# An attention and two-layer feed-forward kernel: x rests moved across segment changes, the last g tile of layer 2 later, the last output tile in two halves

### What is the reference?

```python
kv = np.einsum('bhsd,bhse->bhde', k, v)
out = np.einsum('bhsd,bhde->bhse', q, kv)
rms = np.sqrt(np.mean(out * out, axis=-1, keepdims=True) + 1e-06)
x = (out / rms * g_norm).transpose(0, 2, 1, 3).reshape(2304, 512)
h = x @ w_in                      # 512 x 2048
x = (h * (1 / (1 + np.exp(-h)))) @ w_out    # 2048 x 512
y = ((x @ w_a) * (x @ w_b)) @ w_out2        # 512 x 1536, twice, and 1536 x 512
```

### Which lines change?

Rests 2 and 3 leave the end of a segment's last pair: rest 2 goes ahead of that pair's first product sum, and rest 3 into the first pair of the next segment (in the change into the last segment the rests stay 0 to 3 and 4 to 5). In the last two pairs of the first segment the half sums for x are computed one slot earlier. The fourth operand of the first segment (`first_round(4)` and its half rests) is rounded and rested later, in pair 2. In layer 2 the rounding and the rest of g's tile 3 go from the end of a pair into the next one. The last tile of the output is computed, added and stored in two halves of 256 columns, in the two banks.

```diff
+        def last_quarter(half, c):
+            dst, src = half_tile(GROUPS - 1, TOK_TILES - 1, half)
+            cols = slice(c * (D // 2), (c + 1) * (D // 2))
+            return dst[:, cols], src[:, cols]
+        def last_bank(c):
+            return BANK_D + (tile_turn[DOWN0[-1] - 1] + c) % 2
...
@@ SyncE, end (ScalarE's queue has the same for the other half of the partitions)
-            for j in range(TOK_TILES):
+            for j in range(TOK_TILES - 1):
                 sp.wait_ge(flushed, down0(PAIR0[-1] - 1) + j + 1)
                 sp.dma_start(*half_tile(1, j, 0)).then_inc(stored, 16)
+            for c in range(2):
+                sp.wait_ge(flushed, DOWN0[-1] + c)
+                sp.dma_start(*last_quarter(0, c)).then_inc(stored, 16)
...
@@ TensorE, the last tile
+            def last_down(c):
+                pp, j, cols = PAIR0[-1] - 1, TOK_TILES - 1, slice(c * (D // 2), (c + 1) * (D // 2))
+                bank = last_bank(c)
+                wait_turn(bank)
+                dst = ps[:, bank, 0:D // 2]
+                for f in range(2):
+                    hi, lo = token_tile(g_hi, pp, f, j), token_tile(g_lo, pp, f, j)
+                    pe.matmul(dst, hi, d_hi[:, pp % 2, f, cols], start=(f == 0), stop=False)
+                    pe.matmul(dst, hi, d_lo[:, pp % 2, f, cols], start=False, stop=False)
+                    mm = pe.matmul(dst, lo, d_hi[:, pp % 2, f, cols], start=False, stop=(f == 1))
+                mm.then_inc(down, 1)
...
@@ ScalarE
                 g_round(1, 2)
-                first_round(4)
             def layer1(pp):
...
                 if pp > 2:
                     g_round(pp - 1, 3)
+                else:
+                    first_round(4)
...
             def layer2(pp):
                 part(ua, 0)
-                if pp == PAIR0[2]:
-                    g_round(pp - 1, 3)
+                g_round(pp - 1, 3)
...
                 next_round(pp, 5)
-                g_round(pp, 3)
...
@@ VectorE
                 if pp == PAIR0[seg]:
-                    x_rest(seg, DVE_RESTS[1][4 + n])
+                    x_rest(seg, n)
+            def last_flush(c):
+                t = DOWN0[-1] - 1
+                at = (TOK_TILES - 1) * D + c * (D // 2)
+                dst = xy[:, GROUPS - 1, at:at + D // 2]
+                dve.wait_ge(down, t + 1 + c)
+                nc.vector.tensor_tensor(dst, dst, ps[:, last_bank(c), 0:D // 2], ALU.add).then_inc(flushed, 1)
@@ layer1
                 flush(0, 1)
                 if pp > 2:
                     g_rest(pp - 1, 3)
-                late_rest(pp, 0)
-                if pp == 2:
-                    half_rest(4, 0)
-                if pp == 7:
-                    x_half(2, 1)
+                late_rest(pp, 3)
+                if pp in (6, 7):
+                    x_half(2, pp - 6)
...
                 flush(2, 4)
-                late_rest(pp, 1)
+                late_rest(pp, 4)
                 if pp == 2:
-                    half_rest(4, 1)
+                    half_rest(4, 0)
                 next_rest(pp, 0)
                 if pp in (6, 7):
-                    x_half(*((2, 0), (4, 1))[pp - 6])
+                    x_half(4, pp - 6)
...
                 flush(5, 7)
+                late_rest(pp, 5)
+                if pp == 2:
+                    half_rest(4, 1)
                 next_rest(pp, 1)
-                if pp == 6:
-                    x_half(4, 0)
                 norm(at + 3)
                 attend(at + 3)
+                next_rest(pp, 2)
                 add(u, 0, both(BANK_B))
...
                 silu(pp, 3)
-                next_rest(pp, 2)
-                next_rest(pp, 3)
...
@@ layer2_after_1
                 flush(0, 0)
                 g_rest(pp - 1, 3)
-                late_rest(pp, 0)
+                late_rest(pp, 3)
                 flush(1, 2)
-                late_rest(pp, 1)
+                late_rest(pp, 4)
                 flush(3, 4)
                 add(ua, 0, halves(held[:, 0, :]))
+                late_rest(pp, 5)
                 flush(5, 6)
...
                 gate(pp, 3)
-                g_rest(pp, 3)
@@ layer2
                 flush2(pp - 1, 0)
-                late_rest(pp, 0)
+                g_rest(pp - 1, 3)
+                late_rest(pp, 4)
                 flush2(pp - 1, 1)
-                late_rest(pp, 1)
+                late_rest(pp, 5)
...
                 flush2(pp - 1, 8)
-                g_rest(pp, 3)
                 next_rest(pp, 3)
@@ VectorE, end
+            g_rest(PAIR0[-1] - 1, 3)
-            for j in range(TOK_TILES):
+            for j in range(TOK_TILES - 1):
                 flush2(PAIR0[-1] - 1, j)
+            for c in range(2):
+                last_flush(c)
```

More of the change, by code:

```diff
@@ L469, in _ @@
                             sp.dma_start(*half_tile(0, j, half)).then_inc(stored, 16)
-            for j in range(TOK_TILES):
+            for j in range(TOK_TILES - 1):
                 sp.wait_ge(flushed, down0(PAIR0[-1] - 1) + j + 1)
                 sp.dma_start(*half_tile(1, j, 0)).then_inc(stored, 16)
-            sp.wait_ge(stored, 16 * 2 * GROUPS * TOK_TILES)
+            for c in range(2):
+                sp.wait_ge(flushed, DOWN0[-1] + c)
+                sp.dma_start(*last_quarter(0, c)).then_inc(stored, 16)
+            sp.wait_ge(stored, 16 * (2 * GROUPS * TOK_TILES + 2))
         @block.gpsimd
@@ L957, in _ @@
                     layer2(pp)
-            for j in range(TOK_TILES):
+            for j in range(TOK_TILES - 1):
                 down2(PAIR0[-1] - 1, j)
+            for c in range(2):
+                last_down(c)
         @block.scalar
@@ L1229, in _ @@
                     layer2(pp)
-            for j in range(TOK_TILES):
+            g_round(PAIR0[-1] - 1, 3)
+            for j in range(TOK_TILES - 1):
                 act.wait_ge(flushed, down0(PAIR0[-1] - 1) + j + 1)
                 nc.scalar.dma_start(*half_tile(1, j, 1)).then_inc(stored, 16)
+            for c in range(2):
+                act.wait_ge(flushed, DOWN0[-1] + c)
+                nc.scalar.dma_start(*last_quarter(1, c)).then_inc(stored, 16)
         @block.vector
```

### Where does the old version spend its time?

One profiled execution on the slowest core, in us unless ns is written; L12 is line 12 of the kernel. 1 busy time (PEld: TensorE's weight loads), 2 busy tenths in 40 slices (PEclk: granted clock), 3 DMA queues, 4 the chain that ended last, 5 costly groups with the idle time before them and its releaser, 6 DMA issues.

```text
span 885.1 us, 17050 instructions
## 1 busy us (share of the span) xinstructions
PE 867.4 (98%) x6626; PEld 823.6 (93%) x6626; DVE 515.2 (58%) x816; ACT 279.9 (32%) x467; POOL 607.7 (69%) x889
## 2 busy tenths in 40 slices
PE   7999999999999999999989999999999999999998
PEld 7799899999989999999989899999999999999996
DVE  2657656757786666565775354463574553644536
ACT  2864534534533232222531221122152212212210
POOL 1666545556557777766668697887989876877760
PEclk9999999999999999999999999999999999999999
DMA  9865123111011011111101012011110340210104
GB/s 263 189 153 103 51 64 67 49 49 49 25 48 48 26 48 49 49 48 49 49 25 49 24 52 69 24 49 49 48 49 24 114 114 24 71 45 29 48 26 107
DMA packets 47102, 55.62 MB, mean 63 GB/s; under 512 B 11952, under 2 KB 32432, under 8 KB 47024
## 3 DMA queue, kind: packets, MB, share of 16 engines
q1 hardware_dynamic: 44304, 49.55, 20.4%
q10 hardware_dynamic: 2720, 4.98, 1.9%
HBM read 49.81 MB, written 4.72 MB: 62 GB/s over the span
## 4 chain that ended last, share of the span: by engine, by line
PE 91%; DVE 5%; DMA 1%; issue 1%; ACT 1%; SPq 1%; POOL 0%; DVEq 0%; ACTq 0%
PE ps L740 46%; PE ps L810 8%; PE ps L811 7%; PE ps L812 7%; PE ps L832 5%; PE ps L834 5%; PE ps L833 5%; PE ps L757 3%; PE ps L700 2%; DMA kvq<-in_q_dram 1%; DVE x_lo L1324 1%; PE ps L710 1%; PE ps L674 1%; PE ps L688 1%; DVE g_lo L1373 1%
## 5 line engine op out<-in xcount | busy, mean ns | idle before, releaser
L740 PE MATMUL ps<-x_hi,w_hi 128*128 128x288 f32 x1064 | 229.6, 297 | 1.5 <-ACT kept L1067 0.8
L740 PE MATMUL ps<-x_lo,w_hi 128*128 128x288 f32 x1064 | 228.0, 296 | 0.0
L740 PE MATMUL ps<-x_hi,w_lo 128*128 128x288 f32 x1064 | 227.0, 295 | 0.0
L740 PEld LDWEIGHTS ps<-x_hi,w_hi 128*128 128x128 f32 x1064 | 174.8, 188 | 13.2 <-issue 4.6
L740 PEld LDWEIGHTS ps<-x_hi,w_lo 128*128 128x128 f32 x1064 | 171.7, 189 | 0.0
L740 PEld LDWEIGHTS ps<-x_lo,w_hi 128*128 128x128 f32 x1064 | 170.3, 188 | 0.0
L1067 ACT COPY kept<-ps 128x576 f32<-128x576 f32 x114 | 73.2, 642 | 272.6 <-PE ps L740 272.0
L810 PE MATMUL ps<-g_hi,d_hi 128*128 128x288 f32 x512 | 153.7, 300 | 5.3 <-DVE xy L1387 4.1
L491 POOL TENSOR_SCALAR w_hi<-wt 128x256 fp32r<-128x256 f32 x152 | 68.9, 453 | 126.5 <-PE ps L740 119.9
L1387 DVE TENSOR_TENSOR xy<-xy,ps 128x288 f32<-128x288 f32 x224 | 101.0, 453 | 88.6 <-PE ps L812 87.4
L811 PE MATMUL ps<-g_lo,d_hi 128*128 128x288 f32 x512 | 150.8, 295 | 0.0
(11 more groups left out here) (102 smaller groups left out, 1223.3 us busy)
## 6 DMA issues: line engine op xcount, KB each, us to landing
raw<-in_moe_w_out_dram SPq DMA_DIRECT2D x28, 512.0 KB, 3.8
raw<-in_moe_w_in_dram SPq DMA_DIRECT2D x15, 512.0 KB, 3.6
raw<-in_moe_w_a_dram SPq DMA_DIRECT2D x12, 512.0 KB, 3.6
raw<-in_moe_w_b_dram SPq DMA_DIRECT2D x12, 512.0 KB, 3.5
kvq<-in_k_dram SPq DMA_DIRECT2D x12, 288.0 KB, 4.8
kvq<-in_v_dram SPq DMA_DIRECT2D x12, 288.0 KB, 5.8
out_dram<-xy SPq DMA_DIRECT2D x27, 128.0 KB, 2.4
kvq<-in_q_dram SPq DMA_DIRECT2D x16, 144.0 KB, 6.2
```

The costliest lines, as they stand in the source:

```text
L740: mm = pe.matmul(ps[:, bank + s, 0:PART], w, x[:, n, c, s * PART:(s + 1) * PART], start=(begins and first), stop=last, skip_group_check=no ...
```

### How fast was the old version?

| what | value |
|---|---|
| median of three runs | 887.79 us (886.97 to 888.91) |
| the profiled execution | 886.97 us, span 885.1 us |
| TensorE matmuls busy | 867.4 us, 98% of the span |
| VectorE busy | 515.2 us, 58% |
| GpSimd busy | 607.7 us, 69% |
| ScalarE busy | 279.9 us, 32% |
| granted TensorE clock | full speed in all 40 slices |
| 12 matmuls of a step, away from waits | 1.59 to 1.60 us |
| one tile of layer 1, by the distance of two additions | 0.8 us |

### Did it help?

Faster: a run takes 0.76% less time than it did.

| | before | after |
|---|---|---|
| median | 887.63 us (4 runs, 886.97 to 888.91) | 880.70 us (4 runs, 880.28 to 881.70) |
| the profiled execution, span | 886.97 us, 885.1 us | 881.70 us, 879.9 us |
| TensorE matmuls busy | 867.4 us | 867.1 us |

The ratio is 0.9924 with a 95% interval of 0.9911 to 0.9936. The time fell by 6.9 us, where 884.1 us and a range from 882.8 us were forecast: the direction is right, the gain almost twice as large. On another chip the same kernel took 880.76 us against 887.76 us, a ratio of 0.9914 (0.9895 to 0.9934).

A forecast was written before the change was run, and what follows sets the result against it. TensorE was taken to bound the kernel; gains of 1.6 us twice, 0.3 us at the last change and 0.2 to 0.4 us at the tail made about 3.8 of 887.8 us, so 884.1 us, range 882.8 to 886.2.

The forecast's parts named there:

- The bound: Whole kernel: TensorE is busy for 867.4 of 885.1 us, so only its idle time and the tail can be won.
- everything outside the first two changes and the tail: Only the change into the last segment was counted: 0.3 us, from the last g tile's copy no longer preceding ScalarE's first part.
- The last g tile of layer 2: Change into the last segment: its copy no longer stands before ScalarE's first part, 0.3 us gained.
- The first two segment changes: TensorE's waits of 2.0 and 2.1 us for PSUM banks shrink to 0.3 to 0.4 us each, 3.2 us gained together.
- the step that rest 2, at about 1.6 us, would fit just within TensorE's step: Segment's last pair: rest 2 delays bank additions by about 1.6 us, just within TensorE's 1.6 us before it wants that bank.
- The tail: After the last matmul: halved addition about 0.42 us, not 0.69, bank perhaps 0.1 us late, store's fixed time unchanged; 0.2 to 0.4 us gained.
- The way to the other side: Rest 2 and the fuller first pair delay additions at all three changes, 1 to 1.5 us of new waits each, ending at 888.5 us.

### Why was the prediction right in direction and wrong in size?

The prediction said 884.1 us and the kernel takes 880.7 us: 6.9 us gained, where 3.8 us were forecast. The main cause of the gain is that TensorE no longer waits at ten places where a long instruction of VectorE or ScalarE stood in front of a short one that frees a PSUM bank. The prediction saw the largest of them, at the two segment changes, and priced nearly all the others at nothing: with the rests alone moved the kernel gained 3.0 us (885.0 against 888.0 us), and the other parts, each alone, account for the remainder.

- **The bound.** That TensorE bounds the kernel, and only its idle time and the tail can be won, was right. Its busy time is 867.4 us before and 867.1 us after.
- **The step that failed: everything outside the first two changes and the tail was put at 0.3 us.** It was 3.6 us. The fourth operand of the first segment, rounded in pair 2 and not at the end of pair 1, gives 1.05 us: a cast of 1.16 us on ScalarE stood in front of a copy that frees a bank. The half sums of pair 6, one slot earlier, give 0.9 us: a sum of 1.55 us held up the additions that free the bank of a transposition. The prediction has no term for either. The last g tile of layer 2 was forecast at 0.3 us, at the last change alone, and gives 1.7 us at four places (0.81, 0.37, 0.52 and 0.36 us, less 0.35 us): the same cast stands at the end of every pair, and at the start of pairs 17, 20, 22 and 26 it was late enough to matter. At the last change itself it gives only 0.17 us, as TensorE waits for GpSimd's rest of the seventh operand 12 us later. Three lines of TensorE's waits before (total, times, longest) have most of these, one for each part:

```profile
PE ps L810 <- ACT o_sb L976: 0.9, 1, 0.9
PE ps L740 <- ACT kept L1067: 0.8, 2, 0.6
PE ps L710 <- DVE xy L1387: 0.7, 1, 0.7
```

- **The first two segment changes, forecast -3.2 us.** The sum was nearly right, by two errors that cancel, which is luck. Forecast was that 1.6 us of the 2.0 us of waiting would go at each change and 0.3 to 0.4 us stay. In fact all went: in the 12 us behind each change TensorE is busy for all 12, and its matmuls start 2.4 and 2.5 us earlier. Rest 3 had been costed at up to 1.89 us, its duration at the old place, where an instruction of GpSimd overlapped it; at the new one GpSimd has nothing under way when it starts, and it takes 1.35 us. On the other side stands the step that rest 2, at about 1.6 us, would fit just within TensorE's step. Moved right behind rest 1 it meets GpSimd's subtraction for the down weights, the two rests take up to 4.51 us and not 2.7 us, and TensorE waits 0.6 and 1.3 us at tile 10 of the pair, which wants the bank of tile 8. What failed was the duration and not the count of the order: with that subtraction cut to 8 columns the two rests took 2.69 us in pair 7 and the wait there was gone, and the two new waits shrank by 0.74 and 1.12 us. The trace before already had rest 1 at 2.15 us in that place. The net of the changes is 2.7 us by the start times of the matmuls.
- **The tail, forecast -0.2 to -0.4 us.** The number came out, 0.28 us, but not by the way that was forecast, and this is luck too. Forecast was an addition shorter by 0.27 us, a bank 0.1 us late, and a store with the same time behind it. The addition of 256 columns did take 0.42 us, but the bank came 0.27 us late, and the last addition ended 0.13 us later than before, counted from the last matmul of the tile before. What was won lies behind it: from its end to the end of the span it is 2.64 us, where it was 3.05 us.
- **The way to the other side.** New waits did appear, as that sentence had it, 0.8 and 1.5 us by the start times, but in the last pairs of two segments and not at all three changes. They cost 2.3 us, and the gain was large enough to bear them. Moving rest 2 six additions later removes both and puts one of 0.7 us in their place, 1.6 us less by the start times; that kernel took 879.23 us against 880.76 us for the change as it is, on one chip.

The medians over all runs could not have settled this: most single parts are worth 0.1% with an interval as wide. The start times can, where the five parts alone make 6.6 us and the whole change 6.6 us, and so can the medians of the runs at a mean granted clock of 0.999 or more, where the parts make 6.5 us and the whole change 6.8 us.

### What carries over to other kernels?

When one engine is busy for 98% of the span, list every wait of it over the whole span, however small, and give each part of a change the one that it could end: here ten waits, 0.4 to 1.5 us each by the start times, made 9.0 us, 1.0% of the time, and new ones took back 2.7 us of it. Ask of each long instruction which short one stands behind it in the same queue and frees a buffer, and whether the two can change places; then look for the wait that the long one makes where it now stands. Place long SBUF to SBUF work of VectorE where GpSimd waits for others: take its duration from a row where it was undisturbed, and ask what will run beside it at the new place. Before small differences of time are compared, sort the runs by their granted clock.

### What did the runs show of the hardware that was not expected?

- VectorE and GpSimd hold each other up for whole instructions, and the profile counts that as busy time. A GpSimd subtraction of 8 columns took 0.37 us for two when alone and 2.57 us for two under two rests of VectorE; a rest of 1.35 us took 2.44 us beside GpSimd's subtraction of 512 columns, which itself went from 1.29 to 2.41 us. It is not always VectorE that pays: with rest 2 moved behind additions 10 and 11, a rest that started at 651.48 us, 0.04 us ahead of a GpSimd instruction, took its usual 1.34 us, and GpSimd's, which takes 0.74 us alone, took 1.90 us.
- Executions differ in their first 40 us (against one execution of the kernel after, the aligned starts of its variants stood between -2.0 and +2.8 us there), and then two executions of one kernel keep step to within 0.1 us for 840 us. So a difference of 0.3 us behind that point can be read from two traces, while most times of one kernel lie 1 to 3 us apart. In part it goes with the granted clock: in the profiled execution of the kernel after its mean was 0.93 over the first 24 us, and 1.00 in that of the kernel before, and 31 runs of the kernel before fall into 16 at a mean clock of 0.999 or more (median 887.25 us) and 15 below (888.79 us).
- A last store released 0.3 us earlier did not end the span earlier: between the end of the last addition and the end of the span lay 3.05 us with the last tile in one piece, 2.64 us with two halves that started 1.05 us apart, and 3.01 us with halves 0.72 us apart.
